# One expert served from batch 0 alone, batch 0 routed in attention steps 10 to 12

### Which function is being tuned?

```
x = attention(q, k, v)              # 2 batches of 768 tokens, 8 heads of 64: x is 1536 x 512
logits = x @ w_gate                 # 8 experts
expert_idx = argmax(logits, axis=1)
gate_w = softmax(logits)[expert_idx]
for i in range(1536):               # in token order, batch 0 first
    e = expert_idx[i]
    if counts[e] < capacity:        # capacity = 384 rows for each expert
        disp[e, counts[e]] = x[i]
        counts[e] += 1
y = relu(disp @ w1) @ w2            # per expert: 384x512 @ 512x1024 @ 1024x512
out[i] = gate_w[i] * y[expert_idx[i], pos[i]]   # rows that are not kept are 0
```

### What does the change do?

Batch 0 has its logits, choice, queue and table of rows in steps 10 to 12 instead of 12 to 14 and after the end. From batch 0's counts alone the expert with most rows there is chosen; its w1 is loaded, split (on ScalarE in steps 13 and 14; the low parts on VectorE and GpSimd) and its rows of batch 0 gathered while attention goes on. It is served first, with rows of batch 0 only. The list that follows holds every expert whose count over both batches, cut at 384, is more than what was served of it, so that an expert can be served again. Batch 1 is still routed after the last step, but its queue and the two tables now stand between the groups of the first `up`. Zeroing `out` is issued before the last windows of values, and batch 0's rows are stored before the last load of values. Small routing buffers no longer share addresses with the second phase, and the attention buffers are put in another order. The core of the diff:

```diff
-        def gather(pool, i, e):
-            pool.tensor_copy(gather_idx[:], slot_token[:, DS(e, 1), :].rearrange("p a j -> p (a j)")
+        def gather(pool, i, tokens, e, rows=N):
+            pool.tensor_copy(gather_idx[:], tokens[:, DS(e, 1), :].rearrange("p a j -> p (a j)")
                              ).then_inc(idx_set, 1)
             pool.wait_ge(idx_set, i + 1)
             pool.sem_inc(tick, 1)
             for j in range(CJ):
-                pool.indirect_dma_start(out=xg[:, j, :], out_offset=None, in_=x_rows[:],
+                pool.indirect_dma_start(out=xg[:, j, :], out_offset=None, in_=x_rows[0:rows],
                                         in_offset=bass.IndirectOffsetOnAxis(ap=gather_idx[:, j:j + 1], axis=0),
-                                        bounds_check=N - 1, oob_is_err=False).then_inc(x_gathered[j], 16)
+                                        bounds_check=rows - 1, oob_is_err=False).then_inc(x_gathered[j], 16)
...
+                    if p == PAIRS - 1:
+                        sp.wait_ge(normed, STEPS_PER_BATCH)
+                        sp.dma_start(rows[:, 0:TB, :], x_tok[0][:]).then_inc(early_x_stored, 16)
...
+                sp.dma_start(out.rearrange("(p z) d -> p z d", p=P), zeros[:].unsqueeze(1).to_broadcast([P, N // P, DM])
+                             ).then_inc(out_zeroed, 16)
...
-                sp.wait_ge(normed, STEPS_PER_BATCH)
-                sp.dma_start(rows[:, 0:TB, :], x_tok[:, 0:TB, :]).then_inc(x_stored, 16)
-                sp.dma_start(out.rearrange("(p z) d -> p z d", p=P), zeros[:].unsqueeze(1).to_broadcast([P, N // P, DM])
-                             ).then_inc(out_zeroed, 16)
-                sp.wait_ge(normed, STEPS - 2)
-                sp.dma_start(rows[:, TB:NT, 0:DM - P], x_tok[:, TB:NT, 0:DM - P]).then_inc(x_stored, 16)
-                for G in (STEPS - 2, LAST):
-                    tiles = x_tiles(G)
-                    sp.wait_ge(normed, G + 1)
-                    sp.dma_start(rows[:, tiles[0]:tiles[0] + STEP_TILES, DM - P:DM],
-                                 x_tok[:, tiles[0]:tiles[0] + STEP_TILES, DM - P:DM]).then_inc(x_stored, 16)
                 sp.wait_ge(first_ready, 1)
                 e = first_of(sp)
                 for c in range(DC):
-                    if c == DC - 1:
-                        sp.wait_ge(x_gathered[0], 16)
                     load_w1(sp, e, c)
-                sp.wait_ge(x_gathered[CJ - 1], 16)
+                sp.wait_ge(normed, STEPS - 2)
+                sp.dma_start(rows[:, TB:NT, 0:DM - P], x_tok[1][:, :, 0:DM - P]).then_inc(x_stored, 16)
+                for G in (STEPS - 2, LAST):
+                    tiles = slice(x_tiles(G)[0], x_tiles(G)[0] + STEP_TILES)
+                    mine = slice(tiles.start - TB, tiles.stop - TB)
+                    sp.wait_ge(normed, G + 1)
+                    sp.dma_start(rows[:, tiles, DM - P:DM], x_tok[1][:, mine, DM - P:DM]).then_inc(x_stored, 16)
                 for c in range(W2_PARTS):
...
+                    else:
+                        pool.wait_ge(route_set, 2 + ROUTE_CONSTS)
+                        pool.wait_ge(row_part_set, 1)
+                        token_payloads(0)
...
+                pool.wait_ge(early_x_stored, 16)
                 pool.wait_ge(first_ready, 1)
-                e = first_of(pool)
-                pool.wait_ge(slots_ready, 1)
-                gather(pool, 0, e)
-                pool.wait_ge(list_ready, 1)
-                pool.wait_ge(gates_set, 1)
-                pool.wait_ge(out_zeroed, 16)
-                last_place = last_expert(pool)
-                def serve(i, again):
+                first_served = first_of(pool)
+                pool.wait_ge(early_slots_ready, 1)
+                gather(pool, 0, early_token, first_served, TB * P)
+                for c in range(DC // 2, DC):
+                    pool.wait_ge(w1_hi_done, c + 1)
+                    pool.tensor_tensor(w1_lo[:, c, :], w1_raw[:, c, :], w1_hi[:, c, :].bitcast(F32), ALU.subtract
+                                       ).then_inc(w1_split, 1)
+                token_payloads(1)
...
+                pool.wait_ge(x_stored, 16 * X_STORES)
+                pool.wait_ge(slots_ready, 1)
+                pool.wait_ge(list_ready, 1)
+                prefetch(0)
+                gate_payloads()
+                pool.wait_ge(gates_set, 1)
+                pool.wait_ge(out_zeroed, 16)
+                scatter(0, early_token, first_served)
+                last_place = last_expert(pool)
...
-                    if half == 1 and pair + 1 < PAIRS:
+                    if half == 1 and pair + 2 < PAIRS:
                         copy_vsum(pair + 1)
+                    if G == 12:
+                        copy_vsum(PAIRS - 1)
...
-                    if G == 12:
+                    if G == 11:
                         exps_of_logits(0)
-                act.wait_ge(x_turned, LAST)
-                act.activation(x_t[1][:, DC - 1, 0:UNIT_T], score_ps[2][:, 0:UNIT_T], ACT.Copy).then_inc(x_copied, 1)
+                    if G == 13:
+                        split_w1(0, False, range(0, DC // 2))
+                    if G == 14:
+                        split_w1(0, False, range(DC // 2, DC))
+                split_x(0, early_ps)
+                copy_x(LAST - 1)
...
+                def choose_first():
+                    dve.wait_ge(counts_copied, 1)
+                    link(dve.scalar_tensor_tensor(out=key[:], in0=early_counts[:], scalar=float(2 * E), in1=order[0:1, :],
+                                                  op0=ALU.mult, op1=ALU.add))
+                    link(dve.tensor_reduce(top_key[:], key[:], AX.X, ALU.max))
+                    link(dve.tensor_scalar(mark[:], key[:], top_key[0:1, 0:1], None, ALU.is_equal))
+                    dve.scalar_tensor_tensor(out=served[:], in0=early_counts[:], scalar=float(CAP), in1=mark[:],
+                                             op0=ALU.min, op1=ALU.mult).then_inc(chain, 1)
+                    link(dve.tensor_tensor(place[:], mark[:], order[0:1, :], ALU.mult), 2)
+                    link(dve.tensor_reduce(count_f[:], place[:], AX.X, ALU.max))
+                    dve.tensor_scalar(first_expert[:], count_f[:], -1.0, float(E), ALU.mult, ALU.add
+                                      ).then_inc(first_ready, 1)
+                def slots_of(bank, tokens, ready):
+                    table = bank[:, 0:CJ * E * 2].rearrange("p (j e c) -> p j e c", j=CJ, e=E)
+                    link(dve.tensor_copy(token_f[:], table[:, :, :, 0]))
+                    dve.scalar_tensor_tensor(out=tokens[:].rearrange("p e j -> p j e"), in0=token_f[:],
+                                             scalar=float(NONE_TOKEN), in1=table[:, :, :, 1], op0=ALU.add, op1=ALU.add
+                                             ).then_inc(ready, 1)
...
+                    if G == 10:
+                        dve.wait_ge(lg_done, 1)
+                        dve.tensor_copy(early_lg[:], lg_of(turn_ps[1])).then_inc(early_lg_copied, 1)
+                    if G == 12:
+                        dve.wait_ge(position_ready, 1)
+                        hots(range(0, TB))
...
+                    if G == 10:
+                        dve.wait_ge(early_lg_copied, 1)
+                        choose(0, early_lg[:])
+                    if G == 11:
+                        early_queue = queue_in(prob_ps[0])
+                        dve.wait_ge(queue_done, 1)
+                        dve.tensor_copy(early_counts[:], early_queue[0:1, TB, :]).then_inc(counts_copied, 1)
+                        positions(0, early_queue)
+                        choose_first()
                     if G == 12:
-                        choose(0, lg_of(turn_ps[1]))
+                        dve.wait_ge(early_table_done, 1)
+                        slots_of(turn_ps[1], early_token, early_slots_ready)
                     if G == 13:
-                        gates(0)
+                        split_w1(0, [0])
                     if G == 14:
-                        dve.wait_ge(queue_done, 1)
-                        link(dve.tensor_tensor(at[:, 0:TB], lg_of(turn_ps[1]), chosen[:, 0:TB], ALU.mult))
-                        dve.tensor_reduce(position[:, 0:TB], at[:, 0:TB], AX.X, ALU.add).then_inc(position_ready, 1)
-                dve.wait_ge(position_ready, 1)
-                hots(range(0, TB))
+                        split_w1(0, [1])
...
+                split_x(0, early_ps, [0, 1])
                 dve.wait_ge(x_turned, LAST + 1)
-                dve.tensor_copy(x_t[1][:, DC - 1, UNIT_T + P:S], prob_ps[1][:, 0:2 * P]).then_inc(x_rest_copied, 1)
+                dve.tensor_copy(x_t[1][:, DC - 1, UNIT_T + P:S], score_ps[1][:, 0:2 * P]).then_inc(x_rest_copied, 1)
+                split_x(0, early_ps, [2])
...
+                positions(1, queue)
+                dve.scalar_tensor_tensor(out=used[:], in0=queue[0:1, TB, :], scalar=float(CAP), in1=served[:],
```

(219 more changed lines are left out.)

353 lines of the change are left out of this document (141 added, 212 removed).

### What does the profiler show before the change?

The page is one execution under the profiler, slowest core; times in us unless marked ns, Lnnn a source line. Parts: engine busy times, 40 slices in busy tenths (PEclk is TensorE's granted clock), DMA queues, the critical chain, the costliest instruction groups (busy, mean ns, idle before and its releaser), DMA issues.

```text
span 216.6 us, 4960 instructions
## 1 busy us (share of the span) xinstructions
PE 187.4 (87%) x1765; PEld 160.2 (74%) x1765; DVE 121.0 (56%) x264; ACT 105.2 (49%) x238; POOL 77.8 (36%) x149
## 2 busy tenths in 40 slices
PE   0597989999999988660899999999999999999970
PEld 0475868778767766450699988899998889998850
DVE  3547979888858886686744585016487005550000
ACT  2366779879867644205534583134385115441110
POOL 7348755676554430057170001128000116300112
PEclk9999999999999999955589999999999999999995
DMA  5799999989773599928889827615450112300111
GB/s 145 204 197 233 224 126 267 208 183 256 191 171 98 152 371 381 355 92 315 324 310 405 315 98 238 247 52 200 146 186 2 48 48 84 110 0 3 48 48 48
DMA packets 35061, 38.62 MB, mean 178 GB/s; under 512 B 20128, under 2 KB 23712, under 8 KB 35040
## 3 DMA queue, kind: packets, MB, share of 16 engines
q1 hardware_dynamic: 33152, 32.44, 53.2%
q0 software_dynamic: 1680, 5.51, 7.2%
q10 hardware_dynamic: 208, 0.39, 0.6%
HBM read 29.68 MB, written 8.65 MB: 177 GB/s over the span
## 4 chain that ended last, share of the span: by engine, by line
PE 71%; DMA 11%; DVE 8%; POOL 3%; issue 3%; ACT 2%; POOLq 0%; SPq 0%; DVEq 0%
PE h_ps L1323 24%; PE y_ps L1337 23%; PE out_ps L1102 5%; DMA qn<-in_q 4%; PE score_ps L1072 3%; DMA vn<-in_v 3%; PE prob_ps L1086 3%; PE score_ps L1061 2%; PE turn_ps L1042 2%; DMA xg<-x_rows,gather_idx 2%; PE turn_ps L1109 2%; PE x_ps L1299 2%; PE turn_ps L1049 1%; PE turn_ps L1118 1%; DMA out<-y,scatter_idx 1%
## 5 line engine op out<-in xcount | busy, mean ns | idle before, releaser
L645 POOL DMA_INDIRECT out<-y,scatter_idx x9 | 9.0, 998 | 77.1 <-ACT y L788 77.1
L1019 DVE SCALAR_TENSOR_TENSOR h_lo<-h_ps,h_hi 128x384 fp32r<-128x384 f32 x24 | 13.3, 554 | 40.6 <-ACT h_hi L779 40.6
L1323 PE MATMUL h_ps<-x_hi,w_hi 128*128 128x384 f32 x96 | 31.8, 342 | 0.7 <-ACT x_hi L772 0.7
L1323 PE MATMUL h_ps<-x_hi,w_lo 128*128 128x384 f32 x96 | 31.6, 340 | 0.0
L1323 PE MATMUL h_ps<-x_lo,w_hi 128*128 128x384 f32 x96 | 31.6, 340 | 0.0
L1337 PE MATMUL y_ps<-w_hi,h_hi 128*128 128x512 f32 x72 | 28.2, 392 | 0.0
L1337 PE MATMUL y_ps<-w_hi,h_lo 128*128 128x512 f32 x72 | 28.0, 390 | 0.0
L1337 PE MATMUL y_ps<-w_lo,h_hi 128*128 128x512 f32 x72 | 28.0, 389 | 0.0
L693 ACT ACTIVATE prob<-score_ps,nmax 128x118 f32<-128x118 f32 x96 | 25.3, 357 | 2.5 <-DVE nmax L847 2.5
L779 ACT ACTIVATE h_hi<-h_ps 128x384 fp32r<-128x384 f32 x24 | 11.8, 492 | 27.7 <-PE h_ps L1323 27.7
L788 ACT ACTIVATE y<-y_ps,gate_now 128x512 f32<-128x512 f32 x9 | 6.2, 690 | 34.9 <-PE y_ps L1337 34.9
(11 more groups left out here) (174 smaller groups left out, 340.5 us busy)
## 6 DMA issues: line engine op xcount, KB each, us to landing
w_raw<-in_moe_w SPq DMA_DIRECT2D x24, 512.0 KB, 4.7
qn<-in_q SPq DMA_DIRECT2D x8, 384.0 KB, 5.3
vn<-in_v SPq DMA_DIRECT2D x8, 384.0 KB, 4.8
out<-zeros SPq DMA_DIRECT2D x1, 3072.0 KB, 15.3
vwin<-in_v SPq DMA_DIRECT2D x16, 176.0 KB
kn<-in_k SPq DMA_DIRECT2D x7, 384.0 KB, 3.8
x_rows<-x_tok SPq DMA_DIRECT2D x1, 1536.0 KB, 6.7
vwin<-in_v SPq DMA_DIRECT2D x16, 82.5 KB
```

What stands on the lines that cost most here:

```text
L1019: dve.scalar_tensor_tensor(out=h_lo[:, g, :], in0=h_ps[g % 2][:, 0:CAP], scalar=0.0, in1=h_hi[:, g, :].bitcast(F32), op0=ALU.max, op1=ALU. ...
L1323: last = pe.matmul(h_ps[g % 2][:, 0:CAP], a[:, c, g * P:(g + 1) * P], b[:, c, :], start=at == 0, stop=at == DC * 3 - 1)
```

### What were the times without the change?

| what | value |
| --- | --- |
| device time, median of 3 | 219.62 us (219.25 to 220.72) |
| the profiled execution | 218.34 us, span 216.6 us |
| TensorE busy | 187.4 us (87%) |
| VectorE, ScalarE, GpSimd busy | 121.0, 105.2, 77.8 us |
| DMA moved | 38.62 MB, mean 178 GB/s |
| last step's values end, from the span's start | 86.45 us |
| first, second, third `up` begin | 106.39, 142.41, 176.75 us |

### What happened to the run time?

The edit cost 0.61% of the run time.

| | before | changed |
| --- | --- | --- |
| device time, median of 12 | 219.68 us | 221.24 us |
| lowest, highest | 218.76, 220.72 us | 219.37, 224.07 us |
| ratio to before, 95% interval | | 1.0061 (1.0033 to 1.0089) |

The change made the kernel 0.6% slower by the ratio.

The account below looks back on a forecast made before the run. Where the change acts, a chain of waits, not an engine, was taken to bound the kernel, and the first up's start to move the end. Terms -9.5 + 4 - 1.7 + 1, given as about -6.5 us: 213 us, range 207.5 to 217.5.

Parts of the forecast that it names:

- a first up (the expert's products with w1) that starts 9.5 us earlier: Start of the first up: near 97 us instead of 106.39, with the last values ending near 90.5.
- The wait before the first up goes: Between last values and first up: only batch 1's logits, 4.8 us, and turning gathered rows, some 1.3 us, remain.
- Attention gets 4 us longer: Last attention steps: queued transfers delay w1 and ScalarE's split, VectorE gets added links; last values end near 90.5 us.
- VectorE's added links: Attention: VectorE's added work, counted with the late w1 in one term of 4 us, without its own size.
- the 83 that the sum had: Steps 13 and 14: about 6.7 MB queue from 64.81 us, 18 us at 364 GB/s; ScalarE waits until about 83 us.
- Queue and tables in the first up cost 4 us: Inside the first up: 85 small matmuls for queue and tables at 0.048 us each, 4 us.
- waits on VectorE another 1: Between the groups of the first up: 1 us allowed for waits on VectorE.
- The price of 0.048 us each: Queue and table matmuls in the first up: 2.38/50 = 0.048 us for each of 85.
- the forecast's condition that the clock stays up: First up: takes 16.7 us instead of 18.4 if TensorE's clock stays up.
- The ways to slower: Whole kernel: early expert served again, 247 us, or gather or w1 held up, about 219; over 1% slower had chance 0.11.
- The expert was not served again: After the first service: early expert might need one more up and down, 34 us, 247 in all; called unlikely.
- The milder way: Before the first up: gather or w1 held up by the zeros until past 95 us, leaving about 219 us.

Follow-up runs that it names:

- the first execution profiled: The changed kernel with no further edit, the slow execution profiled with the timed runs: 224.07 us.
- the two executions: The changed kernel with no further edit, profiled twice: 224.07 us first, 221.56 us second.

### Why was the prediction wrong?

The prediction was 213 us, from a first up (the expert's products with w1) that starts 9.5 us earlier; the up started 4.1 us earlier, and the kernel took 221.24 us, ratio to before 1.0061 (1.0033 to 1.0089). The main cause: 15.1 us were taken out of the gap behind attention, but the work was put into the last attention steps, on VectorE above all, and they grew by 11.0 us; another 7.3 us were lost between the starts of the first up and the first down (the products with w2). Of the 11.0 us, 0.5 stood already in step 10, 4.2 came in steps 11 and 12, where TensorE waits for VectorE, 1.6 in step 13, where TensorE had the table's matmuls to do as well and ran at the lower clock, and 4.7 in steps 14 and 15, where w1 was late and its low parts stood on VectorE ahead of attention's copies. Of the 7.3 us, 3.8 were two waits of TensorE for gates that came late. In the runs that took losses away one by one, the late gates were worth 4.7 us, VectorE's low parts of w1 2.3, and the early zeros 1.4 by the medians, which is not clear of the noise. With all three moved the kernel took 212.93 us, ratio 0.9685 (0.9646 to 0.9723). That this is the forecast's 213 is chance: in that run the last values still end 6.4 us later than before the change (92.82 against 86.45 us), where the forecast had 4. The forecast's own terms, besides, add to -6.2 us and not to -6.5.

- *The wait before the first up goes.* Right, in mechanism and size. Predicted were 6.1 us from the last values to the first up; they were 4.85, where they had been 19.94.
- *Attention gets 4 us longer.* This is the step that failed: 11.0 us. The term was made from the queue of transfers alone, with "VectorE's added links" as a remainder. That w1 would queue behind the zeros was seen rightly, though it was used from 88 us on and not from the 83 that the sum had. But it was not the larger part. With the zeros issued late, w1 was there in time and the kernel took 219.84 us, 1.4 us less than the changed kernel by the medians; VectorE's part of w1 then stood in the way itself. With these low parts moved behind attention as well, steps 14 and 15 lost nothing more: from step 13's values to step 15's it took 7.2 us, 7.3 before the change and 12.0 in the changed kernel.
- *What was left out of that step: steps 11 and 12 are paced by a chain through VectorE.* There TensorE waits for VectorE's copies of the probabilities (1.95 and 0.56 us), and batch 0's choices, positions and early expert now come between two steps' copies. By step 13's values the kernel is 6.3 us late, before w1 matters. When the linked operations after steps 10 and 11 were done twice, 3.5 us more on VectorE, TensorE's waits in steps 11 and 12 grew by 1.2 and 2.26 us and the time by 2.4. That this chain sets these two steps is shown. How much of the 6.3 us would come back without it is not: the one run that took the choice of the early expert out gained nothing (212.60 against 212.93 us), and it had also moved GpSimd's fold beside another VectorE operation, which then took 2.49 us. In step 12 TensorE waited 1.54 us for that fold just before it waited for VectorE, so a shorter chain on VectorE alone may give back little there. The one-hot rows and slots, which VectorE makes between the copies of steps 12 and 13, did not lengthen it: the table's 18 matmuls took TensorE 0.75 us, its granted clock was 0.50 between 80 and 84.4 us, behind the waits, its score and probability matmuls took 1.46 and 1.49 us instead of 0.84 and 0.87, and VectorE waited 1.35 and 0.48 us for them. What the fall of the clock cost in all was not separated by a run.
- *VectorE's and GpSimd's parts of w1.* The prediction had no price for them; side by side they do not run. The low part of one chunk takes VectorE 1.22 us alone and 3.19 beside GpSimd's. Moved behind attention, two of them took 2.35 us together and the kernel 2.3 us less.
- *Queue and tables in the first up cost 4 us, waits on VectorE another 1.* The matmuls cost less: in the first execution profiled, the queue and a table half take 0.8 us, the second half 0.47, the gates' table 0.92, so 2.2 in all. The price of 0.048 us each came from a stretch with the clock at 0.63. The waits cost more, and for the gates above all, not for VectorE's splits: GpSimd made the gate payloads behind the second gather, TensorE idled 1.38 us for them and 2.45 us for the finished gates. Predicted were 23.0 us from the first up to the first down, measured 27.0; with the gates made ahead of the gather they are 21.6 and the kernel takes 216.58 us, ratio 0.9815 (0.9781 to 0.9850). Some 1.5 of these 5.4 us are not the gates: the forecast's condition that the clock stays up did not hold in the first of the two executions, where the first twelve matmuls took 3.75 us at a granted clock of 0.54, and it held in the second, where they took 2.22 at 1.00.
- *The ways to slower.* The expert was not served again: three ups, as before. The milder way, w1 held up by the zeros until past 95 us and 219 us in all, is near to what happened to w1 (its last chunk is split from about 95.5 us) and to the time, but by another path: it has the wait for w1 as the only loss, and the measured one has the steps before it and the gates. A time within 1% of before had a chance of 0.13.

### What carries over to other kernels?

Before work is moved from an idle gap into a busy loop, find the engine that the loop's other engines wait for in each turn, and price what is added to that engine as if it were serial, operation by operation; the busy share (VectorE 55% over the span) says nothing of it. Where a result is made early so that a later stage can start, look at what that stage waits for next: here the gates, made last by habit because they had not mattered, became the wait. A low-priority transfer goes behind the loads that someone waits for, not ahead of them on the same queue: with the zeros moved back w1 was issued 6.1 us earlier, though the time fell by only 1.4 us by the medians, because the next wait took its place.

### What did the runs show of the hardware that was not expected?

A VectorE operation beside one of GpSimd's did not slow down in proportion; it stood still until GpSimd was done. In the first execution profiled, VectorE's timeline and GpSimd's:

```profile
69.77 1.26 DVE L922 TENSOR_TENSOR chosen<-tie,first 128x48 bf16<-128x48 f32 x1
...
93.52 3.32 DVE L972 TENSOR_TENSOR w_lo<-w_raw,w_hi 128x1024 fp32r<-128x1024 f32 x1
```
```profile
69.51 1.46 POOL L538 COPY vwin<-vsum 24x1536 f32<-24x1536 f32 x1 [1.03 <-ACT vsum L711]
...
93.40 2.36 POOL L618 TENSOR_TENSOR w_lo<-w_raw,w_hi 128x1024 fp32r<-128x1024 f32 x1 [5.86 <-ACT w_hi L744]
```

The small choice ends at 71.03, GpSimd's copy at 70.97. The low part ends at 96.84, 1.08 us behind the end of GpSimd's part at 95.76, about its time alone. VectorE's two copies from PSUM right behind it, at 96.76 us, ran beside GpSimd's next part and kept their time (1.01 us for the two). The Trainium skill, "SBUF — State Buffer", section "Who interferes with whom", says that a VectorE instruction with two SBUF inputs contends with a GpSimd instruction that reads SBUF for a port pair that the two engines share, and that the one that issues second "fully blocks". By that rule, the trace agrees: 1.26 us against 0.21, and 3.32 against 1.22.

Issuing a transfer was not free either: with the zeros in the queue one issue of SyncE took 3.13 us instead of the 0.65 with the zeros late, so that what SyncE had to issue next came late as well. And after the gates were ready, 1.23 us passed until TensorE's first transposes; by the program, TensorE reads the list's length into a register and enters its loop there. With the gates early no such gap is seen.
